# Strassen products for the four matrix multiplications of a double MLP: 7 of 8 block products, weight combinations streamed from DRAM

**Profile.** The page is one execution under the profiler, slowest core; times in us unless marked ns, Lnnn a source line. Parts: engine busy times, 40 slices in busy tenths (PEclk is TensorE's granted clock), DMA queues, the critical chain, the costliest instruction groups (busy, mean ns, idle before and its releaser), DMA issues.

```text
span 1513.6 us, 20967 instructions
## 1 busy us (share of the span) xinstructions
PE 1500.2 (99%) x8688; PEld 1222.6 (81%) x8688; DVE 753.4 (50%) x1232; ACT 622.7 (41%) x982; POOL 0.7 (0%) x7
## 2 busy tenths in 40 slices
PE   7999999999999999999999999999999999999999
PEld 5778888888888888888888888888888888888887
DVE  6677666766667666676666664222121221212121
ACT  5655554555546455454655443222121222212121
POOL 0000000000000000000000000000000000000000
PEclk9999999999999999999999999999999999999999
DMA  8611210111101111011110212010010101101000
GB/s 299 230 63 64 85 35 29 63 42 57 36 29 63 43 55 37 29 64 42 50 43 8 90 50 84 1 56 30 26 56 1 56 2 55 56 0 57 1 28 28
DMA packets 37615, 81.04 MB, mean 54 GB/s; under 512 B 3216, under 2 KB 3216, under 8 KB 37520
## 3 DMA queue, kind: packets, MB, share of 16 engines
q1 hardware_dynamic: 36368, 77.61, 15.3%
q10 hardware_dynamic: 1152, 2.10, 0.4%
HBM read 58.72 MB, written 20.97 MB: 53 GB/s over the span
## 4 chain that ended last, share of the span: by engine, by line
PE 98%; DVE 1%; ACT 0%; DMA 0%; issue 0%; SPq 0%; DVEq 0%
PE banks L313 32%; PE banks L315 31%; PE banks L314 31%; PE banks L375 1%; PE banks L348 1%; PE banks L359 1%; DMA raw<-w_out 0%; DVE weights L730 0%; DVE hidden_parts L730 0%; ACT L568 0%; ACT hidden_parts L517 0%; DVE stats L752 0%; ACT weights L517 0%; DVE exponentials L757 0%; ACT r_buf L568 0%
## 5 line engine op out<-in xcount | busy, mean ns | idle before, releaser
L313 PE MATMUL banks<-x_parts,weights 128*128 128x512 f32 x1152 | 458.3, 398 | 0.0
L315 PE MATMUL banks<-x_parts,weights 128*128 128x512 f32 x1152 | 449.4, 390 | 0.0
L314 PE MATMUL banks<-x_parts,weights 128*128 128x512 f32 x1152 | 448.9, 390 | 0.0
L313 PE MATMUL banks<-hidden_parts,weights 128*128 128x512 f32 x864 | 337.1, 390 | 0.1
L315 PE MATMUL banks<-hidden_parts,weights 128*128 128x512 f32 x864 | 336.3, 389 | 0.0
L314 PE MATMUL banks<-hidden_parts,weights 128*128 128x512 f32 x864 | 336.2, 389 | 0.0
L861 DVE TENSOR_TENSOR g_buf<-turns,banks 128x512 f32<-128x512 f32 x72 | 49.5, 688 | 422.6 <-ACT turns L683 422.6
L313 PEld LDWEIGHTS banks<-x_parts,weights 128*128 128x128 f32 x1152 | 216.2, 188 | 47.7 <-DVE g_buf L828 0.7
L315 PEld LDWEIGHTS banks<-x_parts,weights 128*128 128x128 f32 x1152 | 216.2, 188 | 46.2
L314 PEld LDWEIGHTS banks<-x_parts,weights 128*128 128x128 f32 x1152 | 216.4, 188 | 42.6
L730 DVE TENSOR_TENSOR hidden_parts<-g_buf,hidden_parts 128x512 fp32r<-128x512 f32 x216 | 149.6, 693 | 138.6 <-ACT hidden_parts L517 138.0
(11 more groups left out here) (48 smaller groups left out, 740.2 us busy)
## 6 DMA issues: line engine op xcount, KB each, us to landing
kq_buf<-kq SPq DMA_DIRECT2D x34, 512.0 KB, 3.6
x_spill<-out_st SPq DMA_DIRECT2D x36, 256.0 KB, 2.5
x_raw<-x_spill SPq DMA_DIRECT2D x9, 1024.0 KB, 5.0
outT<-out_st SPq DMA_DIRECT2D x36, 256.0 KB, 2.3
v_buf<-vT SPq DMA_DIRECT2D x34, 256.0 KB, 2.7
raw<-w SPq DMA_DIRECT2D x16, 512.0 KB, 4.3
raw<-w_out SPq DMA_DIRECT2D x12, 512.0 KB, 5.4
raw<-w_in SPq DMA_DIRECT2D x8, 512.0 KB, 5.1
```

Of the source, the lines that this page charges most:

```text
L313: nc.tensor.matmul(out, w_h, x_h, start=first, stop=False)
L314: nc.tensor.matmul(out, w_h, x_l, start=False, stop=False)
L315: return nc.tensor.matmul(out, w_l, x_h, start=False, stop=last)
```

**Starting point.**

| | before |
|---|---|
| median of 3 runs | 1514.35 us |
| profiled execution, its own time | 1515.42 us |
| its span in the profile | 1513.6 us |
| TensorE matmul (PE), busy | 1500.2 us (99%), 8688 matmuls |
| VectorE (DVE), busy | 753.4 us (50%), 1232 instructions |
| ScalarE (ACT), busy | 622.7 us (41%), 982 instructions |
| GpSimd (POOL), busy | 0.7 us |
| DMA | 81.04 MB moved, 15.3% of the engines' time on the main queue |
| granted TensorE clock | full in every slice |

**Task.**

```python
# q, k, v: (8, 8, 576, 64) f32; attention within chunks of 64 positions
scores = (1/8) * q_c @ k_c.T ; scores -= max(scores) ; attn = exp(scores)
attn = attn / (sum(attn) + 1e-9) ; out = attn @ v_c
x = out as (4608 tokens, 512)
# first MLP
h = x @ w_in            # 512 x 2048
g = h * cos(h)
x = g @ w_out           # 2048 x 512
# second MLP
a = x @ w1 ; b = x @ w2 # each 512 x 1024
h = a * b @ w3          # 1024 x 1024
y = h @ w_out2          # 1024 x 512
```

**Change tried.** One block of 512 tokens (block 0) is computed with plain products, through both MLPs. The other eight blocks go in four superblocks of 1024 tokens, each through four stages (x @ w_in, g @ w_out, x @ [w1 w2], product @ fold). In each stage activation and weight are cut in 2 x 2 quadrants and seven products of sums of quadrants (Winograd's form of Strassen's scheme) replace eight. While block 0 is computed, GpSimd forms four sums of weight quadrants for each of 28 weight items, ScalarE and VectorE split the eight resulting factors, and the seven that the products use are written to DRAM (7 x 2 x 256 x 4 bytes x 128 partitions for an item). The superblocks read them back in slots of 256 KB into a ring of 16, 196 slots in each superblock; a slot serves six matmuls of 512 columns. Partial products that two quadrants share are copied from PSUM by ScalarE (snapshots), and VectorE adds them to the banks; VectorE also makes the sums of activation quadrants. Elementwise work on hidden tiles goes in operations of 1024 columns, and the angle is reduced in one step instead of two. The attention units of the next superblock lie in stage 3. Both MLPs of a superblock follow each other, and the spill of the first MLP's result is gone.

```diff
+PRODUCT = (1, 5, 4, 6, 2, 3, 7)
+PHASES = (1, 2, 4, 6, 5, 7, 3)
+FACTOR = {1: 0, 2: 1, 3: 2, 5: 3, 6: 4, 7: 5, 4: 6}
+SLOTS, RING = 196, 16
+STAGE_AT = {1: 0, 2: 56, 3: 112, 4: 168}
...
+def factor_of(n):
+    m = n % SLOTS
+    if m < 56:
+        return m // 7, FACTOR[PRODUCT[m % 7]]
+    if m < 112:
+        return 8 + (m - 56) % 8, FACTOR[PHASES[(m - 56) // 8]]
+    if m < 168:
+        return 16 + (m - 112) // 7, FACTOR[PRODUCT[(m - 112) % 7]]
+    return 24 + (m - 168) % 4, FACTOR[PHASES[(m - 168) // 4]]
...
+    comb = nc.dram_tensor("combinations", (ITEMS, P, 7, 2, 256), F32, kind="Internal").ap()
...
+            def load_raw(n):
+                if n >= 2:
+                    sp.wait_ge(o_lo, n - 1)
+                if n == 24:
+                    for i in range(4):
+                        sp.wait_ge(fold_stored[i], 64)
+                src = raw_w[n] if n < 24 else fold_spill[n - 24]
+                sp.dma_start(raw_b[:, n % 2, 0:4, :], src).then_inc(raw_landed[n % 2], 16)
+            def store_item(n):
+                sp.wait_ge(o_lo, n + 1)
+                sp.dma_start(comb[n], O32[o_buffer(n)][:, 1:8]).then_inc(o_stored[o_buffer(n)], 16)
...
+            def load_slot(n):
+                item, f = factor_of(n)
+                if n >= RING:
+                    sp.wait_ge(slot_done, n - RING + 1)
+                if n < SLOTS:
+                    sp.wait_ge(o_stored[o_buffer(item)], stores(o_buffer(item), item))
+                sp.dma_start(ring32[:, n % RING], comb[item][:, f]).then_inc(ring_landed[n % RING], 16)
...
+            def subtract(out, a, b):
+                nc.gpsimd.tensor_tensor(out, a, b, ALU.subtract).then_inc(o_sum, 1)
+            for n in range(ITEMS):
+                b12, b11, b21, b22, t1, t2, t3, t4 = [raw_b[:, n % 2, q, :] for q in range(8)]
+                pool.wait_ge(raw_landed[n % 2], 16 * (n // 2 + 1))
+                subtract(t1, b12, b11)
+                subtract(t3, b22, b12)
+                pool.wait_ge(o_sum, 4 * n + 1)
+                subtract(t2, b22, t1)
+                pool.wait_ge(o_sum, 4 * n + 3)
+                subtract(t4, b21, t2)
         @block.tensor
         def _(pe):
...
+            def item_slot(s, stage, i, pos, bank, first):
+                n = slot_by_item(s, stage, i, pos)
+                pe.wait_ge(ring_landed[n % RING], 16 * (n // RING + 1))
+                if i == 0:
+                    pe.wait_ge(xp_lo, xp_los(s, stage, pos))
+                for k in range(2):
+                    m = parts(PS[:, bank, :], [ring[:, n % RING, h, k * P:(k + 1) * P] for h in range(2)],
+                              [XP[:, pos, h, k, :] for h in range(2)], first and k == 0, k == 1, not first)
+                m.then_inc(slot_done, 1)
+            def items(s, stage):
+                attention = stage == 3 and s < SBS
+                for i in range(8):
+                    x = i % 2
+                    if i >= 2:
+                        pe.wait_ge(add_done, adds(s, stage, i - 2, 22))
+                    elif stage == 3:
+                        pe.wait_ge(add_done, adds(s, 2, 0, 21))
+                    elif s > 1:
+                        pe.wait_ge(add_done, adds(s - 1, 4, 0, 21))
+                    else:
+                        pe.wait_ge(u0_done, 8)
+                    item_slot(s, stage, i, 0, x, True)
+                    if attention and i > 0:
+                        attend(unit(s, i - 1))
+                    if i >= 1:
+                        pe.wait_ge(add_done, adds(s, stage, i - 1, 12))
+                    elif stage == 3:
+                        pe.wait_ge(add_done, adds(s, 2, 0, 22))
+                    elif s > 1:
+                        pe.wait_ge(add_done, adds(s - 1, 4, 0, 22))
+                    else:
+                        pe.wait_ge(y0_sb, 1)
+                    item_slot(s, stage, i, 1, 6, True)
+                    if i >= 1:
+                        pe.wait_ge(add_done, adds(s, stage, i - 1, 21))
+                    elif stage == 3:
+                        pe.wait_ge(add_done, adds(s, 2, 0, 12))
+                    elif s > 1:
+                        pe.wait_ge(add_done, adds(s - 1, 4, 0, 12))
+                    item_slot(s, stage, i, 2, 2, True)
+                    if attention:
+                        if i == 0:
+                            pe.wait_ge(add_done, adds(s, 2, 0, 11))
+                        scores(unit(s, i))
+                    pe.wait_ge(snap_done, snaps(s, stage, i, "P1"))
+                    item_slot(s, stage, i, 3, x, False)
+                    if i >= 1:
+                        pe.wait_ge(add_done, adds(s, stage, i - 1, 11))
+                    item_slot(s, stage, i, 4, 3, True)
+                    pe.wait_ge(snap_done, snaps(s, stage, i, "P5"))
+                    item_slot(s, stage, i, 5, 6, False)
+                    pe.wait_ge(snap_done, snaps(s, stage, i, "U2"))
+                    item_slot(s, stage, i, 6, x, False)
+                    if attention:
+                        transposes(unit(s, i))
+            def phase(s, stage, ph, bank, opens):
+                tiles = 8 if stage == 2 else 4
+                for i in range(tiles):
+                    n = slot_by_phase(s, stage, ph, i)
+                    k = (tiles * ph + i) // 2
+                    pe.wait_ge(ring_landed[n % RING], 16 * (n // RING + 1))
+                    if i % 2 == 0:
+                        pe.wait_ge(sp_lo, splits(s, stage, k))
+                    for d in range(2):
+                        m = parts(PS[:, bank + d, :], [ring[:, n % RING, h, d * P:(d + 1) * P] for h in range(2)],
+                                  [XP[:, split_buf(k), h, i % 2, :] for h in range(2)],
+                                  opens and i == 0, i == tiles - 1, not opens)
+                    m.then_inc(slot_done, 1)
+                    if stage == 4 and ph == 0 and i == 1 and s < SBS:
+                        attend(unit(s, 7))
+            def phases(s, stage):
+                pe.wait_ge(add_done, adds(s, stage - 1, 7, 12))
+                phase(s, stage, 0, 6, True)
+                if stage == 4 and s < SBS:
+                    pe.wait_ge(attn_sb, unit(s, 7) + 1)
+                elif stage == 2 and s == 1:
+                    pe.wait_ge(y0_sb, 2)
+                phase(s, stage, 1, 4, True)
+                pe.wait_ge(add_done, adds(s, stage - 1, 7, 22))
+                phase(s, stage, 2, 0, True)
+                pe.wait_ge(snap_done, snaps(s, stage, 0, "P1"))
+                phase(s, stage, 3, 6, False)
+                phase(s, stage, 4, 2, True)
+                pe.wait_ge(snap_done, snaps(s, stage, 0, "U2"))
+                phase(s, stage, 5, 6, False)
+                pe.wait_ge(snap_done, snaps(s, stage, 0, "P5"))
+                phase(s, stage, 6, 2, False)
...
+            def item_hi(n):
+                b, m = o_buffer(n), earlier(n)
+                act.wait_ge(o_sum, 4 * n + 4)
+                if m is not None:
+                    act.wait_ge(o_used, m + 1)
+                    act.wait_ge(o_stored[b], stores(b, m))
+                if n in (2, 3):
+                    act.wait_ge(fold_mm, 8)
+                if n == 24:
+                    act.wait_ge(split0_lo, 8)
+                if n == 26:
+                    act.wait_ge(attn_sb, 12)
+                nc.scalar.copy(O[b][:, :, 0, :], raw_b[:, n % 2, :, :]).then_inc(o_hi, 1)
...
+            def turns0(i):
+                act.wait_ge(o_used, i + 1)
+                if i == 0:
+                    for b in range(4):
+                        act.wait_ge(fold_stored[b], 64)
+                if i >= 2:
+                    act.wait_ge(g0_done, i - 1)
+                nc.scalar.activation(TFI[:, i % 2, :].rearrange("p (c t) -> p c t", c=2), pair0(i), ACT.Copy, bias=0.25,
+                                     scale=0.5 / math.pi).then_inc(turned0, 1)
+            def cosine0(i):
+                act.wait_ge(clamped0, i + 1)
+                nc.scalar.activation(TF[:, i % 2, :], TF[:, i % 2, :], ACT.Sin, bias=half_pi[:, 0:1]).then_inc(cos0, 1)
...
+            def snap_item(s, stage, i, which):
+                pos = {"P1": 0, "P5": 1, "U2": 3, "U3": 6}[which]
+                bank = 6 if which == "P5" else i % 2
+                act.wait_ge(slot_done, slot_by_item(s, stage, i, pos) + 1)
...
+                nc.scalar.copy(SN[:, SN_AT[i % 2][which], :], PS[:, bank, :]).then_inc(snap_done, 1)
...
+                nc.scalar.copy(XP[:, split_buf(k), 0, :, :], g_batch(b, (0, 1, 3, 0, 2, 3, 1)[ph])).then_inc(sp_hi, 1)
...
+            def item_lo(n):
+                b = o_buffer(n)
+                dve.wait_ge(o_hi, n + 1)
+                subtract(O[b][:, :, 1, :], raw_b[:, n % 2, :, :], O32[b][:, :, 0, :], o_lo)
...
+            def angle0(i):
+                turns = TFI[:, i % 2, :].rearrange("p (c t) -> p c t", c=2)
+                angle = TF[:, i % 2, :].rearrange("p (c t) -> p c t", c=2)
```

(253 more changed lines are left out.)

1358 lines of the change are left out of this document (833 added, 525 removed).

**Effect.** The kernel now needs 3.3% less time.

| | before | after |
|---|---|---|
| median | 1514.14 us (4 runs, 1512.82 to 1514.62) | 1464.31 us (4 runs, 1462.95 to 1465.61) |
| span of the profiled execution | 1513.6 us | 1462.2 us |
| 512-column matmuls, fold and both MLPs | 6240 | 5568 |
| TensorE matmul busy | 1500.2 us (99%) | 1374.3 us (94%) |
| VectorE busy | 753.4 us (50%) | 1083.2 us (74%) |

The ratio after to before is 0.9672 (95% interval 0.9655 to 0.9689): 3.3% faster. The predicted time was 1422 us, with a range of 1388 to 1478 us.

A forecast was written before the change was run, and what follows sets the result against it. TensorE was taken to bound the kernel almost everywhere: 1514 us - 153 (fewer matmuls) + 30 (DMA in the preparation) + 30 (waits at stage boundaries) = 1421 us; predicted 1422 us, range 1388 to 1478 us.

The forecast's parts named there:

- The main term: Fold and both MLPs: 512-column matmuls fall from 6240 to 5568, removing 672 x 0.227 = 153 us of TensorE time.
- VectorE close to TensorE: Superblocks: VectorE stays mostly just behind TensorE, but waits open at 15 stage boundaries, 2 us each, 30 us in all.
- the way to the slower side: Superblocks: VectorE and ScalarE hand-overs set the pace, 15% over 1126 us, preparation 60 us behind: about 1590 us; slower 0.04.
- The preparation: Fold end to superblocks: some 68 MB take 200 us at 331 to 346 GB/s; superblocks begin at 265 us, 30 us lost.
- The fold: Start of the kernel, ahead of block 0: the fold was put to end at about 64 us.
- The clock: TensorE: matmuls counted at 0.227 us each, at full clock, with no term for a lower clock.

**Why the prediction was right in its range and 42 us short in its middle.**

**The main term: right.** The prediction said that 672 fewer 512-column matmuls take 672 x 0.227 = 153 us off the path. The trace after has 5568 instead of 6240 of them, and in the last superblock 1176 take 274 us, at full granted clock, where plain products of the same 1024 tokens would be 1344 x 0.227 = 305 us. This is the cause of the gain. Of the 153 us about 51 arrive (1513.6 to 1462.2 us of span). Some 74 us are lost ahead of the four superblocks (the groups of 1024 tokens that use the seven products), which begin at 309 us where TensorE alone would need 235 us by the prediction's count, and some 27 us within them. The main cause of the missing 42 us is in the first part: the weight items are prepared through a loop over two buffers, which the prediction had left out. With two more buffers and nothing else added or left out the kernel took 1422.3 us.

**VectorE close to TensorE: right in the engine and in the total, not in the places.** The prediction gave an item of stage 1 (x @ w_in) 9.0 us on VectorE against 9.5 us on TensorE, and put 2 us of waits on each of 15 stage boundaries, 30 us. The superblocks took 1153.4 us where the prediction's sum had 1126 + 30 = 1156 us. The last one took 273.6 us from one end of a final sum to the next, against 1176 x 0.227 = 267 us: 7 us of waits, 28 us for four. TensorE's waits there are for VectorE's low parts and final sums, as was said. The waits of TensorE in that superblock (us in total, times, longest):

```profile
PE banks L459 <- DVE x_parts L1117: 3.1, 5, 1.5
PE banks L459 <- DVE snapshots L1326: 1.7, 2, 1.4
```

They do not sit on every boundary. Some 1.7 us are at the entry of the superblock, 2.6 us inside stage 2 (g @ w_out), in its first 45 us, and 0.5 us just behind the start of stage 3 (the second MLP's first products; in the three superblocks with attention it has 1.9 us for a softmax); stage 4 (product @ fold) has none. There the prediction had VectorE slower than TensorE, 44 us against 38. It was busy 36 of the 41 us of that stage in the third superblock, and 67 of the 79 us of stage 2 in the last, where 72 us had been put:

```profile
1148.00:1188.80 40.80, 39.06 (x201) 31.68 (x189) 36.29 (x33) 22.69 (x24) 0.00 (x0) 1.00 0.70 210
1263.00:1342.00 79.00, 76.39 (x332) 61.76 (x332) 66.76 (x60) 37.73 (x38) 0.00 (x0) 1.00 0.64 184
```

So 2 us a boundary was a guess, and that its total came out near the 27 us is partly luck. Operations of 1024 columns took 1.23 us where 1.2 had been estimated, and no superblock was paced by VectorE, so the way to the slower side did not come.

**The preparation: wrong, in its cause and its size.** The step was that some 68 MB must pass after the fold, at 331 to 346 GB/s in 200 us, so that the superblocks begin at 265 us and 30 us are lost to DMA. They began at 309 us, 74 us behind TensorE alone. The byte count was about right (70 MB moved between 64 and 309 us), but bandwidth was not the cause. With four raw buffers in place of two, and the same bytes, DMA moved 406 GB/s over 70 us, the superblocks began at 263.5 us and the kernel took 1422.3 us; with six sevenths of the stores left out on top of that they still began at 263.6 us. What bound was the chain through the two buffers that hold the raw weights, which the step did not look at: a 0.5 MB load issued behind a 1.8 MB store landed 7.5 us later, then came 3 to 6 us of sums on GpSimd, 1.9 us on ScalarE and 2.3 us on VectorE before the buffer was free, 16 us a turn for two items. Issuing the load ahead of the store, with nothing else changed, brought the superblocks to 283.3 us and the kernel to 1440.2 us. Moving the sums from GpSimd to VectorE instead, where the four take 1.5 us, gave nothing (1462.7 us, one run): they then stood in VectorE's own line of work.

The Trainium skill, "DMA: Bandwidth & Descriptors", section "Queues, rings and completion order", says that on each DMA engine the descriptors of one queue are consumed in ring order. The runs agree: the same load landed in 7.6 us behind the store and in 5.3 us when issued ahead of it.

That the start of the superblocks with four buffers, 263.5 us, meets the prediction's 265 us is chance. By the prediction it would have been a floor made of bytes. The numbers even agree, 67 MB in the 199.5 us from 64 us on, 335 GB/s; yet without six sevenths of the stores the same start took only 142 GB/s, so it is no such floor. Nor were 331 to 346 GB/s a ceiling. They were means of 10 us windows of the profile before, and the windows from 4 to 14 us and from 20 to 25 us of the same profile have more:

```profile
4.00:14.00 10.00, 4.46 (x39) 3.24 (x40) 5.06 (x8) 4.62 (x9) 0.00 (x0) 1.00 1.04 383
20.00:25.00 5.00, 5.00 (x26) 4.16 (x25) 4.86 (x11) 3.50 (x7) 0.00 (x0) 1.00 1.02 391
```

**The fold: 6 us short.** Its end was put at 64 us. The first matmul of block 0 behind it starts at 70.4 us (timeline of TensorE):

```profile
70.36 0.39 PE L459 MATMUL banks<-x_parts,ring 128*128 128x512 f32 x1
```

Up to there TensorE waited 6.7 us for the first low parts and 4.8 us for the first attention load (4.9 and 4.6 us in the kernel before), and 3.3 us for the softmax on VectorE ahead of the transposes (nothing before). That part is in every run and was not tested by itself.

**The clock: left out.** The prediction kept TensorE at full clock, as the profile before has it. In the first part of the kernel after, where TensorE waited again and again, up to 5.3 us at a time, the granted clock fell. Between 77 and 310 us eight stretches, 34 us together, were granted 1.2 GHz instead of 2.4 GHz. Matmuls of the kernel after behind a wait of 5.3 us, and a little later (timeline of TensorE):

```profile
102.93 0.80 PE L459 MATMUL banks<-x_parts,ring 128*128 128x512 f32 x1 [5.28 <-DVE ring L1117]
103.52 0.63 PE L460 MATMUL banks<-x_parts,ring 128*128 128x512 f32 x1
103.95 0.63 PE L461 MATMUL banks<-x_parts,ring 128*128 128x512 f32 x1
...
109.04 0.39 PE L460 MATMUL banks<-x_parts,ring 128*128 128x512 f32 x1
109.27 0.39 PE L461 MATMUL banks<-x_parts,ring 128*128 128x512 f32 x1
```

They start 0.43 us apart at the low level and 0.23 us apart at the high one. The Trainium skill, "TensorE: Matmul & The Clock Gate", section "Wait — 56ns, not 53.3ns?", gives 426.7 ns cold and 215.7 ns warm for 512 columns; the trace agrees with the first and is 11 ns above the second. TensorE was busy in some 29 of the 34 us and would have done that work in half the time at the high level, so I estimate 14 us lost to the clock; that they follow from the waits is my reading. With four raw buffers only two such stretches (6.8 us) are left, so this part went together with the loop and was not separated from it.

**What stays open.** With four raw buffers the superblocks still begin at 263.5 us and not at 235. Of the 28 us the fold has 6. The first stage of block 0 has 15: its 192 matmuls are 44 us of work at 0.227 us and took from 70.0 to 128.7 us, and VectorE waits 10.8 us between 80 and 160 us for the cosine on ScalarE. The stages behind it have the other 7. No run took that chain apart.

**What to carry to other kernels.**

Where a stage prepares data through few buffers, add up one whole turn (load with all that is queued ahead of it, every engine, until the buffer is free again), divide by the buffers, and set it beside the bytes over the bandwidth; here the turn gave 8.1 us an item, and 2.4 to 2.7 MB at the 406 GB/s seen later give 6 to 7. A load behind a large store of the same queue waits for it (here 7.6 us to landing behind 1.8 MB, 5.3 us ahead of it, 3.8 us behind a seventh of it), so issue it first, or far enough ahead with more buffers: moving the load ahead of the store gave 24 us and two more buffers 42 us. Where no engine and no queue is full in a window, look for such a loop before blaming a resource; DMA engines busy for 89% of the time were no proof that bytes were what bound.

**What the runs showed of the hardware.**

GpSimd's sums of 128x256 took 2.95 us for four in some places and 5.8 us in others. Timeline of the kernel after at a slow and at a fast place:

```profile
137.68 2.29 DVE L1117 TENSOR_TENSOR ring<-raw_items,ring 128x2048 fp32r<-128x2048 f32 x1
138.25 5.83 POOL L441 TENSOR_TENSOR raw_items<-raw_items 128x256 f32<-128x256 f32 x4 [4.73 <-DMA raw_items<-raw_w]
139.88 1.75 DVE L1117 TENSOR_TENSOR x_parts<-hidden,x_parts 128x1024 fp32r<-128x1024 f32 x1
...
208.33 2.57 DVE L1117 TENSOR_TENSOR x_parts<-banks,x_parts 128x1024 fp32r<-128x1024 f32 x2
208.76 2.95 POOL L441 TENSOR_TENSOR raw_items<-raw_items 128x256 f32<-128x256 f32 x4 [4.61 <-DMA raw_items<-raw_w]
```

At the slow place VectorE's operations read both operands from SBUF, and one of them takes 1.75 us where such an operation has a mean of 1.23 us; at the fast place one operand comes from PSUM (banks). The Trainium skill, "GPSIMD Engine Reference", section "Specifications", says that GpSimd shares its SBUF interfaces with VectorE and contends with VectorE instructions that have two SBUF inputs; these rows agree, and no run isolated it. So do the other items of this trace: where such a VectorE operation ran for less than a fifth of the time of the four sums they took 2.9 to 3.4 us, and where it ran for more than half of it 3.7 to 6.8 us. Leaving out six sevenths of the stores did not shorten the sums (mean of one 1188 ns, against 1005 ns in the kernel after), which speaks against DMA traffic as the cause.

DMA moved 406 GB/s over 70 us, reads and writes together, most of it in transfers of 512 and 1792 KB, in the kernel with four raw buffers; the kernel before had reached 383 GB/s over 10 us (from 4 to 14 us of its span).
